# The first four tiles' scores as plain fp32 products of the loaded q and k

### What does this kernel compute?

```python
batch, n_heads, seq, head_dim = (4, 8, 576, 64)          # q, k, v, all fp32
scores = (1.0 / np.sqrt(D)) * np.matmul(q, k.transpose(0, 1, 3, 2))
kth = np.partition(scores, -32, axis=-1)[..., -32:-31]
scores = np.where(scores >= kth, scores, -1000000000.0)
attn = np.exp(scores - np.max(scores, axis=-1, keepdims=True))
attn = attn / (np.sum(attn, axis=-1, keepdims=True) + 1e-09)
x = np.matmul(attn, v)                                   # -> (2304, 512), heads side by side
# router: 8 experts, 2 of them per row; for each row and chosen expert:
out[row] += weight * (np.maximum(x[row] @ w1[e], 0.0) @ w2[e])
```

### What was edited?

- The scores of tiles 0 to 3 (`DIRECT = MID = 4`, all of head 0) are made by a new function `direct_scores`: for each bank one plain fp32 product of `q_raw[0]` and `k_raw[0]`, of their first 64 partitions only.
- The first halves of q and k of head 0, pair 0, are counted on a semaphore of their own, `first_in`; PE waits for it alone, and for constants and pads only ahead of tile 4.
- ACT copies tiles 0 and 1, then casts head 0, copies tiles 2 and 3, casts head 1, and copies tile 4.
- DVE's two subtractions go; POOL makes the low parts of head 0 as well as head 1.
- SP's load of pair 1's first head waits for POOL's two low parts of head 0 and for all four direct products.

```diff
@@ -50,6 +50,7 @@
     KB = S // P
     KREST = S - KB * P
     BODY = 2 * QT
+    DIRECT = MID
     ITERS = PAIRS // 2
     AHEAD = 5
     EXP_AHEAD = 2
@@ -215,7 +216,7 @@
         qk_in = [sem(f"qk_in{h}") for h in range(2)]
         qk_hi = sem("qk_hi")
         qk_lo = sem("qk_lo")
-        first_lo = sem("first_lo")
+        first_in = sem("first_in")
         v_in = [sem(f"v_in{u}") for u in range(2)]
         x_out = [sem(f"x_out{u}") for u in range(2)]
         scores_done = sem("scores_done")
@@ -315,7 +316,8 @@
         def load_raw(eng, tile, source, pair, h):
             for half in range(2):
                 eng.dma_start(tile[half * HD:(half + 1) * HD, :],
-                              source[bass.ds(pair, 1), h * HD:(h + 1) * HD, :].rearrange("a p s -> (a p) s")).then_inc(qk_in[h], 16)
+                              source[bass.ds(pair, 1), h * HD:(h + 1) * HD, :].rearrange("a p s -> (a p) s"))\
+                    .then_inc(first_in if pair == h == half == 0 else qk_in[h], 16)
 
         @block.sync
         def _(sp):
@@ -335,6 +337,7 @@
             for u in range(2):
                 sp.sem_inc(x_out[u], 1)
 
+            sp.sem_inc(qk_in[0], 32)
             for h in range(2):
                 load_raw(sp, q_raw[h], q_t, 0, h)
             sp.wait_ge(ones_ready, 4)
@@ -342,7 +345,10 @@
                 load_v(u, u)
             for h in range(2):
 
-                sp.wait_ge(*((first_lo, 2) if h == 0 else (qk_lo, 4)))
+                sp.wait_ge(qk_lo, 2 * h + 2)
+                if h == 0:
+
+                    sp.wait_ge(scores_done, DIRECT)
                 load_qk(1, h)
             sp.wait_ge(zeros_ready, 1)
             sp.dma_start(x_dram[N:N + 1, :], zeros[0:1, :]).then_inc(zero_out, 16)
@@ -425,9 +431,9 @@
                 pool.wait_ge(qk_hi, 4 * pair + 2 * h + 2)
                 nc.gpsimd.tensor_tensor(kL[u][h][:, :], k_raw[h][:, :], kH[u][h][:, :], ALU.subtract).then_inc(qk_lo, 1)
 
-            pool.sem_inc(qk_lo, 2)
-            low_q(0, 0, 1)
-            low_k(0, 0, 1)
+            for h in range(2):
+                low_q(0, 0, h)
+                low_k(0, 0, h)
 
             def normalise(i, u, first=False):
 
@@ -575,13 +581,13 @@
 
             for h in range(2):
                 load_raw(act, k_raw[h], k_t, 0, h)
-            high_q(0, 0, 0)
-            high_k(0, 0, 0)
-            for g in range(2):
-                copy_scores(g, g, ps_p if g % 2 else ps_s)
-            high_q(0, 0, 1)
-            high_k(0, 0, 1)
-            for g in range(2, AHEAD):
+            act.wait_ge(first_in, 32)
+            for h in range(2):
+                for g in range(2):
+                    copy_scores(2 * h + g, 2 * h + g, ps_p if g % 2 else ps_s)
+                high_q(0, 0, h)
+                high_k(0, 0, h)
+            for g in range(DIRECT, AHEAD):
                 copy_scores(g, g, ps_p if g % 2 else ps_s)
             for g in range(EXP_AHEAD):
                 exponentials(g, g)
@@ -760,12 +766,6 @@
                 dve.wait_ge(last_step, 2 * n + 2)
                 nc.vector.tensor_tensor(o_fin[:, 1, j0:j1, :], o_raw[:, 1, j0:j1, 0:HD],
                                         o_rec[:, 1, j0:j1, 1:2].to_broadcast([P, j1 - j0, HD]), ALU.mult).then_inc(last_norm, 1)
-
-            dve.wait_ge(qk_hi, 1)
-            rest = qS[0][0][0:HD, 0:S]
-            nc.vector.tensor_tensor(rest, q_raw[0][0:HD, :], rest, ALU.subtract).then_inc(first_lo, 1)
-            dve.wait_ge(qk_hi, 2)
-            nc.vector.tensor_tensor(kL[0][0][:, :], k_raw[0][:, :], kH[0][0][:, :], ALU.subtract).then_inc(first_lo, 1)
 
             bodies(dve, body)
 
@@ -934,6 +934,15 @@
 
         @block.tensor
         def _(pe):
+            def direct_scores(g, ps):
+
+                if g >= 2:
+                    pe.wait_ge(scores_copied, g - 1)
+                for b in range(2):
+                    mm = nc.tensor.matmul(ps[:, b, 0:HALF], q_raw[0][0:HD, g * P:(g + 1) * P],
+                                          k_raw[0][0:HD, b * HALF:(b + 1) * HALF], start=True, stop=True)
+                mm.then_inc(scores_done, 1)
+
             def make_scores(i, g, s, first=False, ps=ps_s):
                 u, j = (s // QT) % 2, s % QT
                 heads = [0, 1] if j == MID else [j // (MID + 1)]
@@ -987,10 +996,12 @@
                     mm = nc.tensor.transpose(to[0:HD, (j - j0) * P:(j - j0 + 1) * P], o_fin[:, 1, j, :], ident[:, :])
                 return mm
 
+            pe.wait_ge(first_in, 32)
+            for g in range(DIRECT):
+                direct_scores(g, ps_p if g % 2 else ps_s)
             pe.wait_ge(consts_ready, 10)
             pe.wait_ge(pads_ready, 4)
-            pe.wait_ge(first_lo, 2)
-            for g in range(AHEAD):
+            for g in range(DIRECT, AHEAD):
                 make_scores(0, g, g, True, ps_p if g % 2 else ps_s)
 
             def body(i, first, last):
```

### What does the profiler show before the change?

How to read it: one execution, slowest core, us unless ns; L and a number is a source line. 1 busy time by engine, 2 the same in 40 slices (tenths; PEclk the granted TensorE clock), 3 DMA queues, 4 the chain that set the end, 5 groups by cost and what they waited for, 6 DMA issues and landing times.

```text
span 1310.6 us, 20173 instructions
## 1 busy us (share of the span) xinstructions
PE 1089.4 (83%) x5919; PEld 902.8 (69%) x5920; DVE 920.3 (70%) x1790; ACT 585.2 (45%) x1249; POOL 741.2 (57%) x602
## 2 busy tenths in 40 slices
PE   4777777787876787777778389999999999999997
PEld 3556666676665666666667278878888888788886
DVE  7999999999999999999998862425242424242221
ACT  3555556555555555555555342424242424242221
POOL 4878777778787778787874113334343433342222
PEclk7988898889889988887998589999999999999999
DMA  7502210221122012201200144343333424211120
GB/s 236 167 10 55 55 31 25 55 55 29 27 55 55 23 33 55 55 15 41 55 10 14 37 172 166 110 136 109 131 124 123 140 96 163 78 56 62 54 66 1
DMA packets 78047, 97.63 MB, mean 74 GB/s; under 512 B 47839, under 2 KB 47839, under 8 KB 77986
## 3 DMA queue, kind: packets, MB, share of 16 engines
q1 hardware_dynamic: 67346, 66.12, 16.6%
q0 software_dynamic: 10320, 30.16, 7.1%
q10 hardware_dynamic: 320, 0.59, 0.2%
HBM read 79.80 MB, written 20.71 MB: 77 GB/s over the span
## 4 chain that ended last, share of the span: by engine, by line
DVE 54%; PE 31%; DMA 10%; issue 2%; POOL 2%; ACT 1%; POOLq 0%; DVEq 0%; SPq 0%
DVE work L722 23%; DVE top L728 21%; PE ps_o L1126 14%; PE ps_h L1100 12%; DVE top L714 7%; DMA out<-y_sb,out_rows 4%; DMA prev<-out,out_rows 3%; DMA xin<-x_dram,tile_rows 2%; PE ps_s L1111 2%; PE ps_x L1083 1%; PE ps_o L1034 1%; POOL out_rows L490 1%; DVE y_sb L919 1%; DVE o_rec L750 0%; DVE W L850 0%
## 5 line engine op out<-in xcount | busy, mean ns | idle before, releaser
L1034 PE MATMUL ps_o<-vA,pT 128*128 128x128 f32 (+3 forms) x1600 | 282.6, 322 | 58.0 <-ACT pT L596 57.9
L452 POOL TENSOR_SCALAR probs<-scores,top 128x576 f32<-128x576 f32 x142 | 244.7, 1723 | 140.8 <-DVE top L728 113.9
L1034 PEld LDWEIGHTS ps_o<-vA,pT 128*128 128x128 f32 (+3 forms) x1600 | 227.1, 204 | 116.0 <-ACT pT L596 88.4
L728 DVE MAX8 top<-work 128x8 f32<-128x576 f32 x432 | 304.6, 746 | 0.0
L1126 PE MATMUL ps_o<-W,hh 128*128 x688 | 223.9, 397 | 5.2 <-DVE hl L904 5.2
L1100 PE MATMUL ps_h<-W,xh 128*128 (+1 forms) x688 | 224.7, 398 | 1.4 <-DVE xl L883 1.4
L722 DVE MATCH_REPLACE8 work<-top,work 128x576 f32<-128x576 f32 x288 | 211.6, 742 | 0.0
L456 POOL TENSOR_TENSOR probs<-probs,expd 128x576 f32<-128x576 f32 x142 | 199.8, 1407 | 11.8
L1009 PE MATMUL ps_p<-ident,probs 128*128 128x128 f32 x576 | 106.0, 313 | 110.1 <-POOL probs L456 108.7
L919 DVE SCALAR_TENSOR_TENSOR y_sb<-ps_o,slot_weight,prev 128x512 f32<-128x512 f32 x43 | 32.3, 751 | 220.5 <-PE ps_o L1126 116.3
L501 POOL DMA_INDIRECT out<-y_sb,out_rows x43 | 52.2, 1213 | 214.3 <-DVE y_sb L919 205.6
(11 more groups left out here) (146 smaller groups left out, 1630.1 us busy)
## 6 DMA issues: line engine op xcount, KB each, us to landing
raw<-w SPq DMA_DIRECT2D x16, 2048.0 KB, 9.3
q_raw<-q_t SPq DMA_DIRECT2D x64, 144.0 KB, 2.9
k_raw<-k_t SPq DMA_DIRECT2D x60, 144.0 KB, 3.0
out<-zeros SPq DMA_DIRECT2D x18, 256.0 KB
vA<-v SPq DMA_DIRECT2D x32, 128.0 KB, 2.4
x_dram<-o_fin SPq DMA_DIRECT2D x32, 128.0 KB, 2.2
xin<-x_dram,tile_rows POOLq DMA_INDIRECT x43, 3.4
prev<-out,out_rows POOLq DMA_INDIRECT x43, 3.3
```

The source lines that it names most:

```text
L452: nc.gpsimd.tensor_scalar(probs[:, s % PRING, :], scores[:, s % RING, :], top[:, s % RING, ROUNDS - 1, 7:8], None, ALU.is_ge).then_inc(mas ...
L728: nc.vector.max(top[:, r, n + 1, :], work[:, a, :])\
L1034: mm = nc.tensor.matmul(ps_o[a:z, 0:P], pT[0:rows, s % 2, c * P + a:c * P + z], vA[u][0:rows, h, c, :], start=(c == 0), stop=(c == KB))
```

### What were the times without the change?

| what | value |
|---|---|
| median of 3 runs | 1311.79 us (1311.41 to 1312.60) |
| profiled execution | 1312.3 us, its span 1310.6 us |
| DVE busy | 920.3 us, 70% of the span |
| PE busy | 1089.4 us, 83% |
| POOL busy | 741.2 us, 57% |
| ACT busy | 585.2 us, 45% |
| mean granted clock of TensorE | 0.919 |

### What happened to the run time?

The edit hardly moved the run time (-0.2%).

The changed kernel took 1310.6 us in the median, the one before 1312.9 in the same comparison: a ratio of 0.998, 95% interval 0.9972 to 0.9989. That is 2.6 us less (1.4 to 3.7), as much as the bound of 0.2% that the prediction gave; the interval is wide beside the 2.09 that was forecast. Against the 1311.79 that the prediction started from, 0.998 is 1309.2; it said 1309.7, with a range of 1307.6 to 1311.4. A second comparison (e10) gave 0.9976 (0.996 to 0.9993), and the kernel before against itself (e11) 1.0002 (0.9988 to 1.0016). The profiled execution took 1308.52, its span is 1306.8.

A forecast was written before the change was run, and what follows sets the result against it. DVE's unbroken top-32 search was taken as the bound, so only its start counts. The second MAX8 at 9.40 instead of 11.49 gains 2.09: 1311.79 - 2.09 = 1309.7 us, range 1307.6 to 1311.4.

The forecast's parts named there:

- DVE's unbroken run is the bound and its start is all that counts: Attention phase: DVE's top-32 search runs unbroken from 12 to 700 us, with one wait of 0.2, so only its start counts.
- Landing of the first halves at 4.44, PE at 4.50: Kernel start: first halves of q and k land at 4.44 us, semaphore instruction of 0.08 included; PE starts at about 4.50.
- A record of 288 columns costs 0.480: Direct products on PE: each fp32 matmul trace entry of 288 columns takes 0.480 us, the upper bound; the lower was 0.240.
- Rival (b): Direct products on PE: fp32 records are as fast as fp32r, 4.01 us gained, 1307.8; chance 0.08.
- Second MAX8 at 9.40: DVE's search start: 4.50 + 4.90 puts the second MAX8 at 9.40 us, 2.09 earlier than before.
- The table load may be held behind the new wait and ends at 5.8: ACT at the start: the 1.28 us table load, if held, still ends before tile 0's product at 6.76; costs nothing.
- Tile 4 at 16.7, first mask at 19.9, 2.6 us of slack at tile 5: Behind the start: tile 4's product 1.8 us later, POOL's first mask at about 19.9, tile 5's slack 2.6 of 4.4 left.
- SP's later loads cost nothing: SP: pair 1's q and k loads wait until 12.95 and 16.7 instead of 8.3 and 14.9; no cost.
- Rival (a): Direct products on PE: clock rises under them, for instance at 6.5 us; 3.2 us gained, 1308.6; chance 0.15.
- Rival (c): First expert's products after the search: PE's low clock costs 1.05 us, half the gain left, 1310.7; chance 0.13.
- Rival (d): POOL's low parts and first masks take double beside DVE: tile 5 stalls 6.2 us, +4.1 net, 1315.9; chance 0.04.
- The gain is real and mostly too small for this measurement: Whole kernel: chance 0.64 of a result within 0.2% (2.6 us), 0.33 faster by more, 0.03 slower by more.

The follow-up runs named there:

- e10: The changed kernel as it is, timed and traced once more against the kernel before; ratio 0.9976.
- e11: The kernel before as it is, timed and traced once more against itself; ratio 1.0002.
- e3: The changed kernel with direct products made only of the upper 16 bits of q and k, as bf16; ratio to the kernel before 0.9995.
- e4: The changed kernel with one tiny Copy on ACT ahead of the wait for the first halves, so the table load runs early; ratio to the kernel before 0.9983.
- e5: The changed kernel with five extra subtractions on POOL between the low parts of head 0 and head 1; ratio to the kernel before 1.0003.
- e7: The changed kernel with direct products over all 128 partitions, PE waiting for all halves; executed once, no ratio, search ended at 712.74 us.
- e8: The changed kernel with early table load, SP's three semaphore instructions behind its q loads, DVE's first round tile by tile; ratio to the kernel before 0.9975.
- e9: e8 with three more fp32 products over all 128 partitions on PE while it waits for the loads; ratio to the kernel before 0.9971.

### Why was the prediction right, point by point?

- *DVE's unbroken run is the bound and its start is all that counts*: right, 692.1 to 692.4 in twelve traces of thirteen, and the thirteenth is the one with a stall made on purpose. The wait of 0.2 that the prediction counts inside the run lies ahead of it.
- *Landing of the first halves at 4.44, PE at 4.50*: 4.27 and 4.32. The load itself took 3.25 instead of 3.4 and scatters (PE began at 4.45 in e3, 4.42 in e4, 4.54 in e10), the semaphore instruction cost its 0.07. So part of the 2.14 is this trace's quick landing.
- *A record of 288 columns costs 0.480*, the upper of two bounds: exactly that. Rival (b) fell. The rule of the Trainium skill (FP8 and Floating Point Precision, TensorE Precision Notes) that a true fp32 product is four passes agrees: 2 records of 0.480 for 288 columns at 1.2 GHz are four times 0.240.
- *Second MAX8 at 9.40*: 9.35. This hit has two small errors in it that nearly offset each other, which was luck: the products began 0.18 early, and from there it took 5.03 instead of 4.90, 0.11 of that the table load (e4: 4.92).
- *The table load may be held behind the new wait and ends at 5.8*: the step was wrong, though nearly harmless. It was held behind tile 0's product as well, ran from 6.69 to 7.97, and DVE's first MAX8 came at 8.67, not at 7.48. The idle of 1.2 between the first two MAX8 did not appear; it went to before the first. e4 shows what hung on it: 0.1 of the path and 0.5 of tile 5's slack.
- *Tile 4 at 16.7, first mask at 19.9, 2.6 us of slack at tile 5*: mis-sized. Tile 4 ran from 17.29 for 2.26, since POOL's `low_k` of head 1 ended at 17.0 and since I had let the level be high there as in the one trace of before, where e11 has it low; the first mask came at 21.39, and the slack was 1.0. Its direction and its verdict (free) held, and e5 measured the edge.
- *SP's later loads cost nothing*: right, they went out at 12.98 and 17.06 (12.95 and 16.7 forecast), and DVE has no wait.
- *Rival (a), the level rises under the products*: it stayed low, also for tile 4. *Rival (c), half the gain is lost to the clock after the search*: not as such, but the clock in the last tiles moves the end by 3 us from run to run, more than the 1.05 that the rival gave it. *Rival (d), POOL becomes the bound*: not at the size of the change; 1.0 us away from beginning.
- *The gain is real and mostly too small for this measurement*: 0.2%, with an interval of 0.11 to 0.28%, lies at the bound and clear of no change. That the first comparison gave 2.6 and not 2.1 proves nothing more, as 1.4 to 3.7 takes in both.

### What carries over to other kernels?

When one engine runs unbroken to the end of a phase, cost an edit by what it does to the start of that run and to nothing else, and take the start from the chain of waits; then look for who else lost slack, since this change spent 3.4 of 4.4 us of it without a trace in the time. An operand that is loaded in parts can be worth more than cheap arithmetic: here it was the two halves that nobody has to wait for that made 1.8 of the 2.1 us. The plain fp32 product is what allows it, since the split one needs both halves, but by itself it saves only 0.3. Where the gain sought is of the size of the scatter, marks within the trace show what ten timed executions do not; take two traces of each kernel, as the landing alone moved them by 0.2 to 0.55.

### What did the runs show that I had not expected?

- PE's level did not rise while it worked on products over 64 rows, from 4.32 to 12.9 nearly unbroken; with all rows it rose between 10.1 and 11.0 (e7), and in the kernel before between 12.46 and 14.97 in one trace and by 12.29 in the other.
- The granted-clock column stands at 1.00 from the start of a span to its first change, whatever the level: in the changed kernel it does so while records stand 0.48 apart. At a span's start the starts of records are the thing to read.
- Of the two loads that PE waits for, the one issued first lands first: k took 2.9 us when issued ahead of q, and 3.6 when q was issued ahead of it (e8, e9).
- A dependent step on DVE costs 0.1 to 0.2 us more than one that alternates with another tile's (e8).
- ACT's table load ran ahead of the wait when the instruction that needs it stands behind one (3.35, kernel before), and behind both when it stands behind two (6.69, changed kernel). That the number of waits decides is my reading of the two programs; no run tests it by itself.
